# A fused attention and two feed-forward layers: the k v products head by head, in one group with the output ahead and the scores

**Profile.** One profiled execution on the slowest core, in us unless ns is written; L12 is line 12 of the kernel. 1 busy time (PEld: TensorE's weight loads), 2 busy tenths in 40 slices (PEclk: granted clock), 3 DMA queues, 4 the chain that ended last, 5 costly groups with the idle time before them and its releaser, 6 DMA issues.

```text
span 1328.5 us, 23399 instructions
## 1 busy us (share of the span) xinstructions
PE 1320.5 (99%) x8189; PEld 1294.3 (97%) x8189; DVE 861.1 (65%) x1674; ACT 601.4 (45%) x1227; POOL 575.3 (43%) x574
## 2 busy tenths in 40 slices
PE   9999999999999999999999999999999999999998
PEld 7999999999999999999999999999999999999998
DVE  8866656656543333347787677777777776777765
ACT  5554333434422222354445555445555446545441
POOL 4642222212216757234444754445644447544431
PEclk9999999999999999999999999999999999999999
DMA  7542322322203343213232243322242322342311
GB/s 193 161 107 49 66 53 60 68 48 65 55 28 109 95 138 100 100 58 96 89 93 78 89 131 96 96 78 78 90 144 83 96 78 79 108 131 89 93 59 49
DMA packets 80166, 118.77 MB, mean 89 GB/s; under 512 B 8112, under 2 KB 61872, under 8 KB 80048
## 3 DMA queue, kind: packets, MB, share of 16 engines
q1 hardware_dynamic: 80048, 117.26, 31.2%
HBM read 100.58 MB, written 14.55 MB: 87 GB/s over the span
## 4 chain that ended last, share of the span: by engine, by line
PE 98%; issue 1%; ACT 0%; DVE 0%; POOL 0%; POOLq 0%; DVEq 0%; ACTq 0%
PE bank L1757 12%; PE bank L1758 11%; PE bank L1759 11%; PE bank L1963 10%; PE bank L1964 10%; PE bank L1965 10%; PE bank L1857 8%; PE bank L1859 8%; PE bank L1858 8%; PE bank L1716 2%; PE bank L1752 2%; PE bank L1725 1%; PE bank L1740 1%; PE bank L1810 1%; PE bank L1700 1%; PE bank L1935 1%
## 5 line engine op out<-in xcount | busy, mean ns | idle before, releaser
L1186 POOL TENSOR_TENSOR wu<-w_r,wu 128x640 fp32r<-128x640 f32 (+1 forms) x132 | 200.6, 1522 | 314.4 <-ACT wu L913 314.4
L1963 PE MATMUL bank<-wd,h_hi 128*128 128x384 f32 x768 | 259.8, 338 | 0.3 <-issue 0.3
L1964 PE MATMUL bank<-wd,h_hi 128*128 128x384 f32 x768 | 257.5, 335 | 0.0
L1965 PE MATMUL bank<-wd,h_lo 128*128 128x384 f32 x768 | 257.1, 335 | 0.0
L1566 DVE SCALAR_TENSOR_TENSOR xt<-bank,pn,xt 128x384 f32<-128x384 f32 x288 | 177.2, 615 | 100.6 <-PE bank L1965 91.5
L940 ACT ACTIVATE h_hi<-h 128x384 fp32r<-128x384 f32 x240 | 124.6, 524 | 193.0 <-DVE h L1516 81.2
L1859 PE MATMUL bank<-x_lo,wu 128*128 128x384 f32 x600 | 202.6, 338 | 0.0
L1857 PE MATMUL bank<-x_hi,wu 128*128 128x384 f32 x600 | 201.4, 336 | 0.0
L1858 PE MATMUL bank<-x_hi,wu 128*128 128x384 f32 x600 | 200.8, 335 | 0.0
L1757 PE MATMUL bank<-xs_hi,wab 128*128 128x384 f32 x576 | 196.3, 341 | 1.5 <-issue 1.0
L1758 PE MATMUL bank<-xs_hi,wab 128*128 128x384 f32 x576 | 193.2, 335 | 0.0
(11 more groups left out here) (149 smaller groups left out, 2489.4 us busy)
## 6 DMA issues: line engine op xcount, KB each, us to landing
w_r<-weight_sums SPq DMA_DIRECT2D x120, 320.0 KB, 2.9
raw<-w SPq DMA_DIRECT2D x48, 576.0 KB, 4.0
unit<-fkq SPq DMA_DIRECT2D x62, 216.0 KB, 4.3
v_in<-v_chunks SPq DMA_DIRECT2D x32, 144.0 KB, 3.9
out<-xt SPq DMA_DIRECT2D x24, 192.0 KB, 4.1
weight_sums<-w_s SPq DMA_DIRECT2D x10, 384.0 KB, 4.4
xt<-ystage SPq DMA_DIRECT2D x48, 72.0 KB, 2.2
weight_sums<-w SPq DMA_DIRECT2D x40, 64.0 KB, 2.6
```

Source lines behind the costliest of these rows:

```text
L1186: eng.tensor_tensor(wu_piece(g, n, 1), wu_raw(g, n), wu_piece(g, n, 0).bitcast(f32), ALU.subtract).then_inc(s_ulo, 1)
L1963: eng.matmul(o, hh, w_hi, start=(f == fs[0]), stop=False)
L1964: eng.matmul(o, hh, w_lo, start=False, stop=False)
L1965: mm = eng.matmul(o, hl, w_hi, start=False, stop=(f == fs[-1]))
```

**Timings so far.**

- median of 3 runs: 1330.67 us (1330.28 to 1331.16)
- the profiled execution's own time: 1330.25 us
- its span in the profile: 1328.5 us
- TensorE matmuls busy: 1320.5 us, 99% of the span
- VectorE, ScalarE, GpSimd busy: 861.1, 601.4, 575.3 us
- granted clock of TensorE: 1.0 of full speed
- share of TensorE in the chain that ended last: 98%

**Task.**

```python
def _attn_ref(q, k, v, f_logit):            # batch 4, heads 8, seq 768, head_dim 48
    f = 1.0 / (1.0 + np.exp(-f_logit))
    for t in range(S):
        state = f[:, :, t, :, None] * state + np.einsum('bhd,bhe->bhde', k[:, :, t], v[:, :, t])
        y[:, :, t] = np.einsum('bhd,bhde->bhe', q[:, :, t], state)

def _moe_ref(x, w_a, w_b, w_out):           # 3072 tokens, d_model 384, d_ff 1536
    return ((x @ w_a) * (x @ w_b)) @ w_out

def _moe2_ref(x, domain_probs, w1, w2):     # 4 domains, d_ff 1024
    p = domain_probs / (domain_probs.sum(-1, keepdims=True) + 1e-09)
    for e in range(E):
        out += p[:, e:e + 1] * (np.maximum(x @ w1[e], 0.0) @ w2[e])
```

**Modification.** From unit 8 on (`CLUSTERED`) the three k v products of both heads together (112 columns of weights, 96 moving columns) become six, one for each head and chunk (48 and 48). They are written to columns 384 to 479 of the banks of PSUM that hold the scores (the two banks of `SETS[0][1:3]` are used for the first four and the last two), and they stand between the output of the unit ahead and the scores of their own unit. That group is at step 3 from the unit's base (step 9 for the output); before, the scores were at step -1 (where the unit ahead had its output at 5) and the k v products at step 2. The transposes stay at step 0. Mask, state, copy of y and store follow at later steps. The splits of the feed-forward's input come 5 steps later, the last checks and the sums of weights 2 steps later, and the first of these sums wait for the last output instead of for the last store of y.

```diff
+    CLUSTERED = 2 * PPB
+    TOGETHER = dict(APART_FROM, scores=3, kv=3, mask=4, state=6, output=9, y=10, store=11)
     NEXT = dict(APART_FROM, load=-20, limit=-9, logs=-6, sums=-4, decays=-3, gates=-3, ends=-2, keys=-1)
     UNIT_AT = {(step, J[u] + after): u for u in range(NU)
-               for step, after in (CLOSE if u < FIRST else NEXT if u == FIRST else APART_FROM).items()}
+               for step, after in (CLOSE if u < FIRST else NEXT if u == FIRST else
+                                   APART_FROM if u < CLUSTERED else TOGETHER).items()}
     BEGIN = J[0] - 10
-    CMIN_AT = J[NU - 1] + 6
+    CMIN_AT = J[NU - 1] + 8
...
     def x_at(n, k):
-        return (-3, -1, 0)[k] if n == 0 else 31 + k if n == 1 else 36 * (n - 1) + 20 + 2 * k
+        return (-3, -1, 0)[k] if n == 0 else 31 + k if n == 1 else 36 * (n - 1) + 25 + 2 * k
...
+        def kv_place(u, cc, n):
+            start = 64 * n
+            if u < CLUSTERED:
+                d = (cc * 2 + n) * D
+                return SETS[two(u)][0][start:start + D, d:d + D]
+            d = UT + cc % 2 * D
+            return SETS[0][1 + cc // 2][start:start + D, d:d + D]
...
             def w_sum(q, n):
                 if n == 0:
                     eng.wait_ge(s_wr, w_loads(q))
-                    eng.wait_ge(s_wst[q % 2], W_STORED * (q // 2)) if q >= 2 else attention_done(eng)
+                    eng.wait_ge(s_wst[q % 2], W_STORED * (q // 2)) if q >= 2 else eng.wait_ge(s_y, NU)
...
-                    for start, d0 in ((0, 0), (64, D)):
-                        a = d0 if u < FIRST else start
+                    for n, start in enumerate((0, 64)):
+                        a = n * D if u < FIRST else start
                         new = st_after(u, cc)[start:start + D, start:start + D]
                         old = st_before(u, cc)[start:start + D, a:a + D]
-                        d0 += cc * 2 * D
-                        kv = SETS[two(u)][0][start:start + D, d0:d0 + D]
+                        kv = kv_place(u, cc, n)
...
             def turn(u):
                 eng.wait_ge(s_kr, u + 1)
-                if before_in_two(u) >= FIRST:
+                if u > CLUSTERED:
+                    eng.wait_ge(s_ys, u - 1)
+                elif before_in_two(u) >= FIRST:
                     eng.wait_ge(s_ys, before_in_two(u) + 1)
...
             def kv(u):
                 eng.wait_ge(s_krt, u + 1)
                 eng.wait_ge(s_v[u % VRING], 16 * (u // VRING + 1))
+                if u >= CLUSTERED:
+
+                    eng.wait_ge(s_mask, 2 * u)
+                    eng.wait_ge(s_st, states(u, 0))
+                    for cc in range(CPU):
+                        for n, start in enumerate((0, 64)):
+                            d = (cc * 2 + n) * D
+                            mm = eng.matmul(kv_place(u, cc, n), krt[:, cc * P2 + start:cc * P2 + start + D],
+                                            v_in[:, u % VRING, d:d + D], start=True, stop=True)
+                    mm.then_inc(s_kv, 1)
+                    return
...
             def output(u):
...
+                if u >= CLUSTERED:
+
+                    eng.wait_ge(s_krt, min(u + 2, NU))
...
                 if (u := at(j, "output")) is not None:
                     output(u)
-                if (u := at(j, "scores")) is not None:
-                    scores(u)
                 if (u := at(j, "kv")) is not None:
                     if u < FIRST - 1:
                         idle(bank[3], AT_KV)
                     kv(u)
+                if (u := at(j, "scores")) is not None:
+                    scores(u)
```

**Forecast.** TensorE was taken to bound the stage. Replacing 0.60 us a unit by 0.43 over 24 units gave 4.1 us less; with a little taken off for waits, the forecast was 1326.9 us, range 1322.5 to 1331.5.

**Effect.** Faster: a run takes 0.54% less time than it did.

| | before | after |
|---|---|---|
| median | 1330.55 us (5 runs, 1330.09 to 1331.16) | 1323.16 us (5 runs, 1321.62 to 1325.72) |
| ratio, 95% interval | | 0.9946 (0.9931 to 0.996) |
| the profiled execution's own time | 1330.25 us | 1323.16 us |
| its span | 1328.5 us | 1321.3 us |
| TensorE matmuls busy | 1320.5 us | 1312.0 us |

The kernel became 0.54% faster, about 7.2 us (the two medians lie 7.4 us apart). In the two profiles TensorE is busy for 8.5 us less and idle for 1.3 us more, which gives the 7.2 us between the spans.

The account below looks back on a forecast made before the run.

Parts of the forecast that it names:

- Only what the small products cost TensorE counts: In the changed stage TensorE has no idle time, so later places of mask, state or store don't count without new waits.
- What goes: Mid-unit, the three wide k v products alone: 0.52 us plus 0.09 us for the switch, 0.60 us a unit, 14.5 over 24.
- What comes: Twelve 48-column k v passes right behind the output: estimated 0.32 to 0.50 us a unit, likeliest 0.43.
- the streams' 0.30: Twelve k v passes behind the output, if only streams counted: 48 of 128 columns would give 0.30 us.
- the output's 0.79 us: Ceiling for the twelve k v passes: the output's twelve passes of the same tile shape, 128 moving columns, take 0.79 us.
- The rival: Twelve k v passes bound by loads and issue, 0.79 us: each unit costs 0.19 us more, 1335.2 us; slower had chance 0.16.
- No new switch is added: In the group, output and k v products share one shape and scores come behind either way: no added switch cost.
- the switch behind the wide products: Large product behind the wide k v products: 0.26 us from its successor instead of 0.173, read as 0.09 us.
- The waits should hold: Scores' banks, krt, sums and splits are ready steps ahead, so no new waits; a little taken off for single places.

**Why the prediction was right, and what it mis-sized.**

The forecast was 1326.9 us in a range of 1322.5 to 1331.5, faster as the likeliest case; the kernel went from 1330.55 to 1323.16 us, about 7.2 us less by the ratio, where the forecast was 3.8 below the 1330.67 us known then. The direction and its reason were right, and the size was about half of what came. The result lies near the lower end of the range, and the changed kernel measured once more (1322.38 us) lies 0.1 us below it.

**The main cause.** The k v products of a unit cost TensorE 0.60 us before and 0.26 us after: as six products by head each streams only its own head's 48 columns where the wide ones stream 96, two heads share the array, and right behind an output whose tiles have the same mode they need no change of mode of their own. That is 0.34 us a unit. It comes 23 times, since the ninth unit has no output ahead of it, which is 7.8 us of a TensorE that waits for nothing in that stage. Neither half does it alone: the new form at the old place measured 1330.81 us (ratio 1.0001), and the old form at the new place 1334.89 us (1.0033).

**"Only what the small products cost TensorE counts" was right.** In all variants the price per unit read from the timeline, times 24, gives the time within 1.5 us. The k v products issued twice cost 0.27 us a unit more, 6.4 us in all; that kernel took 1329.22 us, 6.1 to 6.8 above the changed one.

**What goes, 0.60 us a unit, was right.** It was read from rows, and holds in all groups of the trace. Counting 24 units was not: the ninth saves nothing, since its k v products and scores (1.48 us) and the output that stays behind at its old place (1.65 us) cost the 3.13 us of before.

**What comes, 0.43 us a unit, is the term that was mis-sized.** I took a value between the streams' 0.30 and the output's 0.79 us, in the belief that short passes are bound by loads and issue well above their streams. Measured are 0.26 us in place and 0.27 us for a second set. Even the 0.30, meant as the lower bound, was too high. The output's 0.79 us is 128 columns' streaming and the change of mode behind it: when the k v products follow, the output itself takes 0.69 us, and 48/128 of that is 0.26. A pass also has a floor of 0.022 us (twelve with 24 columns took 0.26 us), so with 48 columns the floor and the streams about meet. With 0.26 for what comes and 23 units the sum would have read 7.8 us less. The rival, 0.79 us and 1335.2 us, failed for the same reason: with 24, 48 and 96 moving columns twelve more passes cost 0.27, 0.27 and 0.50 us, and none cost the output's 0.79.

**"No new switch is added" was right, and mattered more than I gave it.** With the k v products by head behind the scores the kernel took 1326.01 us, one change of mode more; ahead of the output 1330.1 us, two more, the whole gain gone. A change costs 0.14 to 0.17 us. I had read the switch behind the wide products as 0.09 us, which was no change of mode: the large product behind the wide k v products is 0.26 us from its successor, and so is the one behind the transposes (286.30 and 286.56 us in the kernel before), against 0.28 behind small tiles. The exception to "no new switch" is the ninth unit, whose k v products stand right behind a large product. That the form alone is worth nothing at the old place follows, since there it pays for two changes; I had not forecast that case, and the expectation before that run was 3 to 6 us too low.

**"The waits should hold" was nearly right.** One new wait of 0.82 us came at 527 us, behind sums on GpSimd that the change starts two steps later. With the sums two steps earlier it is gone from the profile, but the median (1322.46 us) is that of the unaltered kernel beside it (1322.38 us), so its share of the end is open. In the one profile after the change, 7.8 us of saving less this wait leave 7.0 us, and the spans lie 7.2 us apart; the 0.2 us aren't traced.

**What to carry to other kernels.**

Order the small products on TensorE by tile mode: a product in small tiles is cheap right beside one of the same mode and costs two changes (here 0.33 us) when it stands alone between full ones, while a product that fills nearly the whole array is best beside the large ones. Price a candidate by the start of the second large product behind it less the start of the last one ahead of it, and test form and place apart: each alone won nothing here, together 0.54%. Look at the first and the last unit too, where the neighbour may be missing. Once a pass has few moving columns (48 here), fewer still bring nothing.

**What the runs showed of the hardware.**

- A change of tile mode shows in the trace as a weight load that starts together with its matmul instead of 0.17 us ahead (290.10 and 290.10 against 289.66 and 289.83), and costs 0.14 to 0.17 us: one added change cost 0.14 us a unit (3.6 us in the median), two cost 0.32 us (7.7 us), and the products by head alone between large ones cost 0.33 us more than in their place.
- The mark alone can mislead: behind the wide k v products, with no change of mode, a large product's load starts only 0.03 us ahead of it (290.00 and 290.03), and the price is then 0.09 us and not a change's.
- Float32 passes in tiles of 48 columns, two heads in turn, start every 0.022 to 0.023 us with 24 and with 48 moving columns and every 0.041 us with 96, all at a granted clock of 1.0 of full speed.
- When both heads' passes are ordered one head after the other, the twelve cost 0.38 us instead of 0.26: neighbours in different columns overlap, neighbours in the same columns do so less.
